# A channel product with 16 matmuls per unit in place of 19, its weight halves summed on VectorE

**Profiler page.** The page is one execution under the profiler, slowest core; times in us unless marked ns, Lnnn a source line. Parts: engine busy times, 40 slices in busy tenths (PEclk is TensorE's granted clock), DMA queues, the critical chain, the costliest instruction groups (busy, mean ns, idle before and its releaser), DMA issues.

```text
span 2698.0 us, 35271 instructions
## 1 busy us (share of the span) xinstructions
PE 2691.9 (100%) x14117; PEld 2494.4 (92%) x14117; DVE 2160.8 (80%) x2481; ACT 1082.1 (40%) x1493; POOL 218.4 (8%) x272
## 2 busy tenths in 40 slices
PE   9999999999999999999999999999999999999999
PEld 7999999999999999999999999999999998888888
DVE  7988988899799799888888997997766885665655
ACT  6544433433433333343333334334232663343333
POOL 0111001001011011010010010110110210000000
PEclk9999999999999999999999999999999999999999
DMA  6879678678687687696696686776873210000000
GB/s 219 205 186 229 166 209 197 167 206 195 175 206 188 179 204 178 183 221 162 190 209 166 200 200 175 204 176 176 208 184 109 59 36 25 25 36 34 29 36 32
DMA packets 106642, 417.12 MB, mean 155 GB/s; under 512 B 11408, under 2 KB 33648, under 8 KB 106480
## 3 DMA queue, kind: packets, MB, share of 16 engines
q0 software_dynamic: 35200, 155.73, 32.3%
q1 hardware_dynamic: 71280, 259.14, 27.2%
HBM read 371.57 MB, written 38.93 MB: 152 GB/s over the span
## 4 chain that ended last, share of the span: by engine, by line
PE 99%; DVE 1%; ACT 0%; issue 0%; DMA 0%; DVEq 0%
PE bank L1431 24%; PE bank L1436 24%; PE bank L1432 24%; PE bank L1545 2%; PE bank L1549 2%; PE bank L1547 2%; PE bank L1546 2%; PE bank L1548 2%; PE bank L1568 2%; PE bank L1567 2%; PE bank L1569 2%; PE bank L1574 2%; PE bank L1573 2%; PE bank L1466 1%; PE bank L1376 1%; PE bank L1372 1%
## 5 line engine op out<-in xcount | busy, mean ns | idle before, releaser
L1431 PE MATMUL bank<-w_h,z_op 128*128 128x448 f32 (+1 forms) x3465 | 1227.8, 354 | 0.7 <-ACT z_op L720 0.6
L1432 PE MATMUL bank<-w_l,z_op 128*128 128x448 f32 (+1 forms) x3465 | 1226.4, 354 | 0.0
L1436 PE MATMUL bank<-w_h,z_op 128*128 128x448 f32 (+1 forms) x3465 | 1199.6, 354 | 0.0
L666 ACT ACTIVATE w_h<-w_raw 128x1344 fp32r<-128x1344 f32 (+1 forms) x385 | 486.0, 1262 | 1011.4 <-PE bank L1436 864.7
L1431 PEld LDWEIGHTS bank<-w_h,z_op 128*128 128x128 f32 x3465 | 651.0, 188 | 42.1 <-issue 1.2
L1436 PEld LDWEIGHTS bank<-w_h,z_op 128*128 128x128 f32 x3465 | 650.7, 188 | 41.6
L1432 PEld LDWEIGHTS bank<-w_l,z_op 128*128 128x128 f32 x3465 | 651.0, 188 | 40.7
L1067 DVE TENSOR_TENSOR w_l<-w_raw,w_h 128x1344 fp32r<-128x1344 f32 (+1 forms) x385 | 567.0, 1473 | 62.3 <-ACT w_h L666 61.8
L627 POOL DMA_DIRECT2D w_raw<-in_w_tok x220 | 193.3, 903 | 1843.3 <-DVE w_l L1067 1107.3
L1294 DVE SCALAR_TENSOR_TENSOR hid_l<-bank,hid_h 128x472 fp32r<-128x472 f32 (+1 forms) x216 | 139.8, 647 | 185.5 <-ACT hid_h L920 183.4
L920 ACT ACTIVATE hid_h<-bank 128x472 fp32r<-128x472 f32 (+1 forms) x216 | 121.7, 563 | 278.3 <-PE bank L1549 277.9
(11 more groups left out here) (168 smaller groups left out, 2916.4 us busy)
## 6 DMA issues: line engine op xcount, KB each, us to landing
w_raw<-in_w_tok SPq DMA_DIRECT2D x220, 672.0 KB, 4.7
w_raw<-in_w_tok POOLq DMA_DIRECT2D x220, 672.0 KB, 6.7
z_raw<-z_out SPq DMA_DIRECT2D x85, 576.0 KB, 6.7
z_out<-zf SPq DMA_DIRECT2D x65, 384.0 KB, 5.9
x_win<-in_xin SPq DMA_DIRECT2D x21, 585.0 KB, 7.2
out<-res SPq DMA_DIRECT2D x16, 708.0 KB, 3.1
ends<-u_l POOLq DMA_DIRECT2D x44, 96.0 KB, 2.2
v_raw<-in_v SPq DMA_DIRECT2D x9, 177.0 KB, 3.7
```

The lines of the kernel that those rows point to most:

```text
L666: nc.scalar.activation(w_h[:, s % WRING, :, 0:n], w_raw[:, SLOT[s], :, 0:n], ACT.Copy).then_inc(wh_ready, 1)
L1431: mm(to, zh, w_h[:, slot, k, 0:n], start=(k == 0 and not goes_on), stop=False, skip_group_check=goes_on)
L1432: mm(to, zh, w_l[:, slot, k, 0:n], start=False, stop=False, skip_group_check=goes_on)
L1436: return mm(to, zl, w_h[:, slot, k, 0:n], start=False, stop=(k == KC - 1), skip_group_check=goes_on)
```

**Old kernel.**

| what | value |
|---|---|
| median of 3 runs | 2700.07 us (2699.1 to 2700.07) |
| span of the profiled execution | 2698.0 us |
| TensorE busy, whole span | 2691.9 us (100%) |
| VectorE busy | 2160.8 us (80%) |
| ScalarE busy | 1082.1 us (40%) |
| GpSimd busy | 218.4 us (8%) |
| chain that ended last, by engine | TensorE 99%, VectorE 1% |
| 2120 to 2140 us: TensorE, VectorE, ScalarE busy | 20.00, 15.89, 15.10 us |
| 2200 to 2220 us: TensorE, VectorE, ScalarE busy | 20.00, 17.72, 12.33 us |
| granted TensorE clock in both stretches | 1.00 |

**Computes.**

```python
yr = np.einsum('ts,bsd->btd', w_tok_r, x * cos(x @ w_theta))
yi = np.einsum('ts,bsd->btd', w_tok_i, x * sin(x @ w_theta))
u = x + yr + yi
u = u + np.maximum(u @ w_ch, 0.0)          # the channel product: w_ch is 192 x 192
h = (u.transpose(0, 2, 1) @ U) @ V         # U: 4224 x 32, V: 32 x 4224
u = u + h.transpose(0, 2, 1)
out = u + np.maximum(u @ w_ch1, 0.0) @ w_ch2   # 192 -> 768 -> 192
```

**Modification.** The shared tile's product is no longer taken whole. Its weight is cut in halves of 64 columns; `ch_x` holds the high part of such a half beside its remainder, so one matmul gives the hi x hi sum in one half of the output partitions and the lo x hi sum in the other, and `ch_y` (a high part beside zeros) adds hi x lo. Six matmuls (banks 5 and 6) do the work of nine; the sums that lie in the wrong half are copied across by ScalarE (`crossed`) and added by VectorE in two adds, ahead of relu and add. Both parts of `ends` are now filled by DMA on the SyncE queue from unit 2 on; before, ScalarE copied the high part and GpSimd's queue brought the remainder. The product with U gets its two output halves summed by VectorE, where a matmul with `spread` did it. VectorE takes the remainder of u of unit t+2 before the remainders of the transposed blocks, and the outer tiles' relu and add before the shared one's.

```diff
-                for a, n in ((0, 2), (1, 3), (2, 4)):
-                    dst = bank[5][:, 0:GW]
-                    mm(dst, ch_h[:, n], uh[:, a], start=(a == 0), stop=False)
-                    mm(dst, ch_h[:, n], ul[:, a], start=False, stop=False)
-                    last = mm(dst, ch_l[:, n], uh[:, a], start=False, stop=(a == 2))
-                last.then_inc(mix_ready, 1)
...
+                for a, n in ((0, 0), (2, 3)):
                     dst = bank[3 + a // 2][:, 0:GW]
                     mm(dst, ch_h[:, n], uh[:, a], start=True, stop=False)
                     mm(dst, ch_h[:, n], ul[:, a], start=False, stop=False)
                     mm(dst, ch_l[:, n], uh[:, a], start=False, stop=False)
+                if t:
+                    pe.wait_ge(mix_added, 2 * t)
+                for e in range(2):
...
+                    dst = bank[5 + e][:, 0:GW]
+                    mm(dst, ch_x[:, 3 * e], uh[:, 2 * e], start=True, stop=False)
+                    mm(dst, ch_y[:, e], ul[:, 2 * e], start=False, stop=False)
+                for e in range(2):
...
+                    pe.wait_ge(ends_filled(t)[e], ends_count(t))
+                    last = mm(bank[5 + e][:, 0:GW], ch_x[:, 1 + e], ends_of(t)[:, e], start=False, stop=True)
+                last.then_inc(mix_ready, 1)
```

```diff
+            def cross(t):
+                act.wait_ge(mix_ready, 2 * t + 1)
+                if t:
+                    act.wait_ge(shared_sum, 2 * t)
+                for b, rows, other in ((5, slice(0, 64), slice(64, P)), (6, slice(64, P), slice(0, 64))):
+                    nc.scalar.activation(crossed[rows], bank[b][other, 0:GW], ACT.Copy).then_inc(cross_ready, 1)
```

```diff
+                    dve.wait_ge(mix_ready, 2 * (t + 1))
+                    y = Y[:, TP * p:TP * p + TP:2, g * GW:(g + 1) * GW]
+                    vec.scalar_tensor_tensor(y, psum[:, 3:5, 0:GW], 0.0, y, ALU.max, ALU.add).then_inc(mix_added, 1)
+                    for e, rows in enumerate((slice(0, 64), slice(64, P))):
+                        dve.wait_ge(cross_ready, 2 * (t + 1))
+                        vec.tensor_tensor(bank[5][rows, 0:GW], bank[5 + e][rows, 0:GW], crossed[rows],
+                                          ALU.add).then_inc(shared_sum, 1)
+                    dve.wait_ge(shared_sum, 2 * (t + 1))
+                    y = Y[:, TP * p + 1, g * GW:(g + 1) * GW]
+                    vec.scalar_tensor_tensor(y, bank[5][:, 0:GW], 0.0, y, ALU.max, ALU.add).then_inc(mix_added, 1)
+                if t + 2 < TU:
+                    split_u(t + 2)
                 if t >= 1:
                     split_vt(t - 1)
-                if t + 2 < TU:
-                    split_u(t + 2)
...
+            def sum_g(p):
+                dve.wait_ge(g_copied, 2 * (p + 1))
+                vec.tensor_tensor(g_parts[p][:, 0], g_parts[p][:, 0], g_parts[p][:, 1], ALU.add).then_inc(g_summed, 1)
...
-            def spread_g(p):
-                pe.wait_ge(g_copied, p + 1)
-                mm(bank[G_BANK[p]][0:3 * RANK, 0:GW], spread[:], g_parts[p][:], start=True, stop=True).then_inc(g_summed, 1)
```

More of the change, by code:

```diff
@@ L30 @@
 FG = -(-SEQ // FW)
-BLOCKS = [(0, 0), (1, 0), (0, 1), (1, 1), (2, 1), (1, 2), (2, 2)]
+BLOCKS = [(0, 0), (1, 0), (1, 2), (2, 2)]
+NB = len(BLOCKS)
+CH_PARTS = 5
 INV_2PI = float(np.float32(1 / (2 * np.pi)))
@@ L260 @@
 OF_PAIR = TU // PAIRS
-G_BANK = (6, 3)
 def ring_use(f, last):
@@ L273, in at, with build @@
     return i * per + const
-def build(nc, w_tok, xin, taps_w, w_theta, w_theta_mid, w_theta_twice, w_ch, u, v3, w1, w2, ident_in, spread_in, z_out, out):
+def build(nc, w_tok, xin, taps_w, w_theta, w_theta_mid, w_theta_twice, w_ch, u, v3, w1, w2, ident_in, z_out, out):
     top = ExitStack()
@@ L329, in build @@
         with ExitStack() as first:
-            ch_raw = sb(first, "ch_raw", [P, len(BLOCKS), P])
+            ch_raw = sb(first, "ch_raw", [P, NB * P + NB * 64])
         with ExitStack() as first:
@@ L333, in build @@
         with ExitStack() as first:
-            g_parts_0 = sb(first, "g_parts_0", [2 * RANK, GW])
+            g_parts_0 = sb(first, "g_parts_0", [RANK, 2, GW])
         with ExitStack() as first:
             half_0 = sb(first, "half_0", [P, 2, FW], F32R)
-            g_parts_1 = sb(first, "g_parts_1", [2 * RANK, GW])
+            g_parts_1 = sb(first, "g_parts_1", [RANK, 2, GW])
+            full_l1 = sb(first, "full_l1", [P, 2, FW], F32R)
         w2_raw = sb(early, "w2_raw", [P, FT, D])
-        ch_h = sb(early, "ch_h", [P, len(BLOCKS), P], F32R)
-        ch_l = sb(early, "ch_l", [P, len(BLOCKS), P], F32R)
+        ch_h = sb(early, "ch_h", [P, NB, P], F32R)
+        ch_l = sb(early, "ch_l", [P, NB, P], F32R)
+        ch_x = sb(early, "ch_x", [P, NB, P], F32R)
+        ch_y = sb(early, "ch_y", [P, 2, P], F32R)
         u_s = sb(early, "u_s", [P, TOK_TILES, 2, RANK], F32R)
@@ L352, in build @@
         v_s = sb(late, "v_s", [3 * RANK, FW], F32R)
-        spread = sb(late, "spread", [2 * RANK, 3 * RANK])
+        crossed = sb(late, "crossed", [P, GW])
         with ExitStack() as tail:
@@ L372, in build @@
         g_s = sb(late, "g_s", [3 * RANK, PAIRS * GW], F32R)
-        full_l1 = sb(late, "full_l1", [P, 2, FW], F32R)
         half_s, full_h, full_l = (half_0, half_1), (full_h0, full_h1), (full_l0, full_l1)
@@ L423, in build @@
         ends_first = [sem(f"ends_first{b}") for b in range(2)]
+        ends_start = [sem(f"ends_start{b}") for b in range(2)]
         ends_loaded = [sem(f"ends_loaded{b}") for b in range(2)]
@@ L427, in build @@
         mix_added = sem("mix_added")
+        cross_ready = sem("cross_ready")
+        shared_sum = sem("shared_sum")
         vt_ready = sem("vt_ready")
@@ L484, in ends_filled @@
         def ends_filled(t):
-            return ends_first if t == 1 else ends_loaded
+            return ends_loaded if t > 1 else ends_first if t else ends_start
         def ends_count(t):
-            return 16 * max(t, 1)
+            return 16 if t < 2 else 32 * (t - 1)
+        ch_whole = ch_raw[:, 0:NB * P].rearrange("p (n c) -> p n c", n=NB)
+        ch_half = ch_raw[:, NB * P:].rearrange("p (n c) -> p n c", n=NB)
         def conv_bank(n):
@@ L577, in _, with load_ends @@
                 if s == PER * (CHUNKS - 1) + 13:
-                    sp.wait_ge(tail_lo, 2)
+                    sp.wait_ge(tail_lo, CH_PARTS + 1)
                     sp.dma_start(w2_raw[:], w2).then_inc(w2_loaded, 16)
                 if s == PER * (CHUNKS - 1) + 7:
-                    sp.wait_ge(tail_lo, 1)
+                    sp.wait_ge(tail_lo, CH_PARTS)
                     sp.dma_start(u_raw[:], u).then_inc(tail_loaded, 16)
             sp.wait_ge(acc_free, done)
-            sp.dma_start(spread[:], spread_in).then_inc(spread_loaded, 16)
             sp.dma_start(v_raw[:], v3[0]).then_inc(v_loaded, 16)
[L588 to L592, removed]
+            def load_ends(t):
+                hi, lo = u_h[:, t % 2, 1].bitcast(F32), u_l[:, t % 2, 1].bitcast(F32)
+                to = ends[:].bitcast(F32)
+                sp.wait_ge(uh_ready, t + 1)
+                sp.wait_ge(mix_ready, 2 if t == 2 else 2 * t)
+                sp.dma_start(to[0:64, 0], hi[0:64]).then_inc(ends_loaded[0], 16)
+                sp.dma_start(to[64:P, 1], hi[64:P]).then_inc(ends_loaded[1], 16)
+                sp.wait_ge(ul_ready, t + 1)
+                sp.dma_start(to[64:P, 0], lo[0:64]).then_inc(ends_loaded[0], 16)
+                sp.dma_start(to[0:64, 1], lo[64:P]).then_inc(ends_loaded[1], 16)
+            for t in range(2, TU):
+                load_ends(t)
+                if t == 2:
+                    sp.wait_ge(mix_ready, 4)
+                if t < 6:
+                    b = (0, 2, 1, 3)[t - 2]
+                    sp.dma_start(w1_raw[:, b], w1[:, b]).then_inc(w1_loaded[b], 16)
             def stores(i, last):
@@ L635, in load_ends @@
                 pool.wait_ge(ul_ready, t + 1)
[L636 to L639, removed]
+                pool.wait_ge(acc_ready, (LAST_USE[operand(CHUNKS - 1, 5)] + 1, NS - 1)[t])
                 to, lo, filled = ends_of(t), u_l[:, t % 2, 1], ends_filled(t)
@@ L642, in load_ends @@
                 nc.gpsimd.dma_start(to[0:64, 1], lo[64:P]).then_inc(filled[1], 16)
-            for t in range(3):
+            zeros = (w1_l[64:P, 2], w1_l[0:64, 3], w2_y[:, 0, :, 64:P], w2_y[:, 1, :, 0:64])
+            for t in range(2):
                 load_ends(t)
             pool.wait_ge(acc_free, done)
-            for n, zero in enumerate((w1_l[64:P, 2], w1_l[0:64, 3], w2_y[:, 0, :, 64:P], w2_y[:, 1, :, 0:64])):
+            for n, zero in enumerate(zeros):
                 if n:
@@ L650, in _ @@
                 nc.gpsimd.memset(zero.bitcast(F32), 0.0).then_inc(late_zero, 1)
-            for t in range(3, TU):
-                load_ends(t)
         @block.scalar
@@ L799, in _ @@
                     act.wait_ge(tail_loaded, 16)
-                    nc.scalar.activation(ch_h[:], ch_raw[:], ACT.Copy).then_inc(tail_hi, 1)
```

(117 more changed lines are left out.)

1 line of the change is left out of this document (removed).

**Forecast.** VectorE was taken to bound the tail: 22 x 5.35 = 118 us plus 6 to 7 of late splits, about 124, against TensorE's 116 before, plus 8 us; 2708 us predicted, range 2701 to 2716, slower at 0.70.

**After the run.** The edit cost 0.77% of the run time.

The changed kernel takes 2720.69 us (median of 5, 2718.52 to 2722.49) against 2700.07 us: ratio 1.0077, 95% interval 1.0066 to 1.0088. It is 0.77% slower. The profiled executions have spans of 2716.7 and 2698.0 us, 18.7 us apart; the profiled execution of the changed kernel was the fastest of its five, and those 18.7 us are what the traces can explain.

A forecast was written before the change was run, and what follows sets the result against it.

The forecast's parts named there:

- TensorE's saving would not count: Tail: three products fewer take TensorE from 5.29 to 4.78 us a unit, but VectorE then needs more, about the old 5.29.
- VectorE's unit at 5.34 to 5.4 us: Tail, per 384-token group of one batch pair: VectorE's earlier 4.34 us plus 1.0 to 1.1 us for two new adds.
- The four instructions that it had before: VectorE's tail unit: remainders of transposed blocks 1.48 us, of u 1.36, two relu-and-adds 0.95 and 0.55; 4.34 us together.
- The pair of adds: VectorE's tail unit: two new 384-column adds at 0.49 to 0.55 us each, 1.0 to 1.1 us more a unit.
- About 124 us for VectorE's work in the tail: Whole tail: 22 x 5.35 = 118 us plus 6 to 7, against 22 x 5.29 = 116 us of TensorE before.
- The work besides the units: VectorE in the tail: splitting late weights, 1.1 us per 20 us, 6 to 7 us in all, no longer fits idle time.
- ScalarE as a wash: Tail: ScalarE swaps its two end copies for two crossing copies, with no net effect.
- the copies of the ends as hidden: Tail: moving the ends' copies to the other queue should be hidden.
- the other stages as unchanged: Main token stage and hidden-layer stage: stay limited by TensorE and unchanged.
- The strongest way to the other side: Tail: adds overlap to 5.0 us a unit, late splits fit gaps, about 5 us saved, 2695 us; over 0.2% faster had 0.07.

**Why the prediction was wrong.**

The forecast was slower, by 8 us; the kernel is slower by 20.6. The main cause is VectorE: the change gives it two adds in each of the tail's 22 units, and it becomes the engine that sets the tail. Cut to 8 columns, the adds give 11.4 of the 20.6 us back (2709.3 us); put into the kernel before without any other part of the change, they cost 8.6 us (2708.7 us). A second cause adds some 4 us: the second half of the channel product shares a PSUM bank with the low-rank product, and that makes TensorE and VectorE wait for each other in three units; with the low-rank adds done earlier the kernel took 2716.2 us, 4.5 less.

- **That TensorE's saving would not count: right.** The prediction took three matmuls off a unit of 5.29 us on TensorE and put VectorE above the 4.78 that remain. VectorE's unit is 5.32 us in the trace of the changed kernel, and with three matmuls a unit put back the kernel takes 2718.7 us, no more than without them.
- **VectorE's unit at 5.34 to 5.4 us: right in the sum, by two errors that cancel.** The four instructions that it had before were taken at 4.34 us, their whole durations, and take 4.12 from start to start, as most of them start some 0.08 us before the one ahead has ended. The pair of adds was priced at 1.0 to 1.1 us and takes 1.20: they start 0.59 us apart and the relu-and-add waits for both. The remainders of the transposed blocks, of the same 384 columns, start 0.47 us apart. The Trainium skill, on its page "VectorE: DVE Perf Modes", section "Two Vector instructions with no wait between them", says that an instruction whose operand starts in another quadrant (32 partitions) than the last one used in the same memory is held until the earlier ones have finished; the two adds start at partitions 0 and 64, and by that rule they cannot overlap. The trace agrees with it, 0.59 us against 0.47, and so does the run that put such adds into the kernel before (1.14 us for a pair).
- **About 124 us for VectorE's work in the tail, taken as the tail's length, against 116 before: the step that failed.** The tail went from 115.7 to 134.5 us. Two terms of the sum fell short.
  - No wait was priced. VectorE was idle for 9.9 of the 134.5 us: 5.8 us at the shared bank, 0.85 us ahead of the second unit's product (TensorE could begin its shared part only behind the first unit's last relu-and-add), 0.54 us for a late copy of the ends (the high and low parts of the shared channels) in unit 20, 0.5 us elsewhere, and 2.2 us in gaps of about 0.03 us ahead of the two adds and of the relu-and-add behind them, in each of the 22 units. Only these gaps are inside the 5.32 us of a unit; the other 7.7 us stood nowhere in the sum.
  - The work besides the units was taken at 6 to 7 us and measures 11.8. It was read as what is left of 17.5 busy us in 20 after 16.4 for the units, and the 16.4 rest on the 4.34 us of whole durations. In the trace of before a unit kept VectorE busy for 4.08 us, 15.4 us in 20; that leaves 2.1, or 12 us over the tail.
  - The other way, 22 whole units count two remainders of u (2.5 us) that were done before the tail began. 7.7 and about 5 us too little and 2.5 too much make up the 10.5 us from 124 to 134.5. That the 124 came near the 124.6 us for which VectorE was busy is in part luck.
- **The bank was not looked at.** The wait of TensorE for the low-rank add is in the changed code, in the middle of the product of units 17 to 19, and no term was given to it. It left VectorE idle for 1.75, 2.26 and 1.77 us. With the low-rank adds done earlier on VectorE, each of the three waits fell to 0.36 us and the kernel took 2716.2 us.
- **ScalarE as a wash, the copies of the ends as hidden, and the other stages as unchanged: right for this kernel.** ScalarE is busy 79.5 us in the tail against 78.2, and its crossing copies never held VectorE: the gap ahead of the adds is 0.03 us. With the ends copied by ScalarE and GpSimd's queue as before, the time stays at 2721.1 us. Outside the tail both kernels take 2582 us. But there is little room behind: with VectorE made light, the copies on SyncE's queue close a ring of 5.2 us a unit, and the old route fills ScalarE at 5.00 us in the units with a late weight to copy.
- **The strongest way to the other side, 2695 us with light adds: out of reach.** With the adds cut to 8 columns the kernel takes 2709.3 us, and 2707.4 us with the old route of the ends as well. Both are slower than before.

How the parts add up: in the traces the tail is 18.8 us longer, as VectorE's work is 8.9 us more than the whole tail was before and 9.9 us of idle time come on top. By the runs, the adds put into the kernel before cost 8.6 us and the shared bank 4.5, if the two simply add up; no run took the other 7.5 of the 20.6 us away. Beside the kernel before with the two adds (a tail of 124.5 us, VectorE busy 121.9), the changed kernel has 2.7 us more work and 7.3 us more idle time on VectorE, 5.8 of it at the bank. The smaller waits and the new order of VectorE's work were not tried one by one.

**What to carry to other kernels.**

When work moves from the busiest engine to the second one, add up the second engine's whole stretch first, and then treat that sum as a lower bound: an engine that becomes the limit also starts to pay for every wait that the old limit had covered. Look through the diff for a PSUM bank or a buffer that gets a second user, and ask in which order the two engines reach it; here moving three low-rank adds forward in VectorE's order took back 4.5 us. When busy time is turned into the time that an engine has left, take durations from start to start: overlaps counted twice hid some 5 us of work here. Before a unit is shortened, list every limit on it (an engine's work, or a ring of queue, landing and single buffer): here they stood at 5.32 us (VectorE), 5.2 (the copies of the ends on SyncE's queue), 5.00 (ScalarE, with the ends on their old route) and 4.8 (TensorE). Taking VectorE's adds nearly away, 17.2 us of work, gave 11.4 us.

**What the runs showed of the hardware.**

- A pair of 64x384 adds on the two halves of the partitions costs 1.17 to 1.20 us, more than one 128x768 relu-and-add (0.95 us). Over 8 columns an add still took 176 ns.
- Two waits of TensorE were followed by a lower granted clock, and VectorE's wait behind them was longer. Of the three waits at the shared bank in the changed kernel, the middle one left VectorE idle for 2.26 us and the others for 1.75 and 1.77. The stretch around it (columns as for the whole tail: length, busy times, and the clock behind GpSimd's time):

```profile
2213.00:2216.00 3.00, 2.84 (x13) 2.75 (x14) 0.74 (x2) 1.52 (x3) 0.00 (x0) 0.68 0.00 0
```

  The granted clock is 0.68 on average there, between full speed (2.4 GHz) and half (1.2 GHz), and 0.50 from 2215 to 2217 us. TensorE had stood idle for 1.93 us up to 2213.16; the 384-column matmuls behind start up to 0.32 us apart (2214.17 and 2214.49) where they were 0.17 to 0.18 apart at full speed:

```profile
2214.17 0.52 PE L1553 MATMUL bank<-ends,ch_l 128*128 128x384 f32 x1
2214.49 0.52 PE L1552 MATMUL bank<-ends,ch_h 128*128 128x384 f32 x1
```

  With the adds over 8 columns the first of the three waits had this: TensorE idle for 1.88 us up to 2198.22, a clock of 0.50 from 2199 to 2202 us, and VectorE idle for 2.57 us against 1.77 and 1.77. With three matmuls more per unit TensorE stood idle for 1.36 to 1.40 us, the clock stayed at 1.00 from 2200 to 2220 us, and VectorE's three waits were 1.76 to 1.77 us. A stop alone does not settle it: the first of the three in the changed kernel was 1.87 us long, and the clock stayed at 1.00 from 2204 to 2210.
